# A ring of three row-number columns for the expert tiles, and two small score tiles moved to another group

### What does this kernel compute?

```python
mask = block_i >= block_j                       # blocks of 64
attn = softmax(where(mask, q @ k.T / 8, -1e9))  # (4, 8, 576, 576)
x = (attn @ v), reshaped to (2304, 512)
h = np.maximum(np.maximum(x @ w1, x @ w2), x @ w3)      # 512 -> 768
x = h @ w_out                                            # 768 -> 512
do_compute = x @ w_skip > 0
xc = x[do_compute]
e_idx = np.argmax(xc @ w_gate, axis=1)
for e in range(8):
    mask = e_idx == e
    h = np.maximum(xc[mask] @ w1[e], 0.0)                # 512 -> 1024
    y[mask] = gate_w[mask, None] * (h @ w2[e])           # 1024 -> 512
out[do_compute] = xc + y
```

### What does the change do?

Two things change. In attention the small tiles of blocks 1 and 0 leave the first group for the fourth, the units in which TensorE turns the probabilities are regrouped to match, the sums are taken in other groups, and the warm-up has 36 matmuls for 44. In the expert stage the two columns `rows_get` and `rows_put` become one ring of three columns: ScalarE fills a column once per tile, gather and put read the same one. ScalarE waits for a put's landing before it fills the column again. GpSimd's split of unit 3 also waits for VectorE's split of unit 2. Column numbers in GpSimd's indirect DMAs are picked by branches.

```diff
-TILES = [(None, b) for b in BOTH] + [(h, i) for i in (3, 2, 1) for h in range(2)]
+TILES = [(None, 8)] + [(h, i) for i in (3, 2) for h in range(2)] + [(0, 1), (None, 1), (1, 1), (None, 0)]
...
-GROUPS = [(0, 1, 2), (3, 4), (5, 6), (7, 8)]
-GROUP_END = [3, 5, 7, 9]
+GROUPS = [(0,), (1, 2), (3, 4), (5, 6, 7, 8)]
+GROUP_END = [1, 3, 5, 9]
...
-SUM_GROUPS = [(0, 3), (3, 5), (5, 9)]
+SUM_GROUPS = [(0, 1), (1, 3), (3, 9)]
...
-WARM = 44
+WARM = 36
...
-UNITS = [((0, 0, 4),), ((0, 4, 1), (1, 0, 1), (2, 0, 1)), ((3, 0, 4),), ((4, 0, 4),), ((5, 0, 3),), ((6, 0, 3),), ((7, 0, 2), (8, 0, 2))]
-UNIT_NORMED = [1, 3, 4, 5, 6, 7, 9]
+UNITS = [((0, 0, 4),), ((0, 4, 1),), ((1, 0, 4),), ((2, 0, 4),), ((3, 0, 3), (6, 0, 1)), ((4, 0, 3), (8, 0, 1)), ((5, 0, 2), (7, 0, 2))]
+UNIT_NORMED = [1, 1, 2, 3, 7, 9, 9]
...
+NRING = 3
...
-        rows_get = sb("rows_get", [P, 1], I32, tail)
-        rows_put = sb("rows_put", [P, 1], I32, tail)
+        rows_ring = sb("rows_ring", [P, NRING], I32, tail)
...
             def split_last_unit(i, sets):
+
+                third_split = known(pool, 3 * i + 3)
+                pool.wait_ge(slots_ready, 1)
+                pool.wait_ge(ex_lo, third_split)
                 pool.wait_ge(ex_hi, 4 * i + 4)
...
             def gather(i):
 
-                set_count = known(pool, i - 1)
-                pool.wait_ge(xg_zero, 1)
-                pool.wait_ge(get_set, set_count)
...
+                set_count = known(pool, i)
+
+                def from_slot(slot):
+                    pool.wait_ge(xg_zero, 1)
+                    pool.wait_ge(get_set, set_count)
+                    gather_from(slot)
+
+                in_slot(i, from_slot)
...
-                    pool.wait_ge(put_set, done)
-                    pool.wait_ge(slots_ready, 1)
-                    pool.wait_ge(y_done, done)
-                    put(1, rows_put)
...
+                        pool.wait_ge(slots_ready, 1)
+                        pool.wait_ge(y_done, done)
+                        put(1, rows_ring[:, slot:slot + 1])
...
-            def rows_for_gather(i):
+            def take_rows(i):
 
                 act.wait_ge(rows_in, 16 * i)
-                act.activation(rows_get[:], rows[:, ds(i, 1), 0:1].rearrange("p o c -> p (o c)"), ACT.Copy).then_inc(get_set, 1)
-
-            def rows_for_put(i):
-
-                act.wait_ge(y_out, 16 * i)
-                act.activation(rows_put[:], rows[:, ds(i, 1), 0:1].rearrange("p o c -> p (o c)"), ACT.Copy).then_inc(put_set, 1)
+                if not isinstance(i, int):
+
+                    act.wait_ge(y_out, 16 * (i - 2))
+                act.activation(rows_ring[:, ds(i % NRING, 1)], rows[:, ds(i, 1), 0:1].rearrange("p o c -> p (o c)"), ACT.Copy).then_inc(get_set, 1)
...
                     if not first:
                         x_hi(i + 1, turned_x)
                         keep_x(i + 1)
-                        rows_for_gather(i + 2)
+                        take_rows(i + 2)
                     act.wait_ge(g1_done, 2 * i + 2)
                     unit_hi(1, sets)
                     for u in range(2, 4):
                         act.wait_ge(g2_done, 2 * i + u - 1)
                         unit_hi(u, sets)
-                    if not first:
-                        rows_for_put(i)
```

More of the change, by code:

```diff
@@ L39 @@
 NBOTH = len(BOTH)
-QSLOT = [sorted(BOTH).index(b) for b in BOTH]
-TILES = [(None, b) for b in BOTH] + [(h, i) for i in (3, 2, 1) for h in range(2)]
+QSLOT = {b: sorted(BOTH).index(b) for b in BOTH}
+TILES = [(None, 8)] + [(h, i) for i in (3, 2) for h in range(2)] + [(0, 1), (None, 1), (1, 1), (None, 0)]
 KEYS = [BLOCK * (i + 1) if h is None else P * (i + 1) for h, i in TILES]
@@ L54 @@
 S_HALF = SEQ // 2
-S_COL = [0, S_HALF, S_BANK + S_HALF, 0, S_BANK, 0, S_BANK, 0, S_BANK]
-S_READY = [1, 1, 1, 2, 3, 4, 5, 6, 7]
-BANK_END = [3, 3, 3, 4, 5, 6, 7, 8, 9]
+S_COL = [0, 0, S_BANK, 0, S_BANK, 0, 2 * P, S_BANK, S_BANK + 2 * P]
+S_READY = [1, 2, 3, 4, 5, 6, 6, 7, 7]
+BANK_END = [1, 2, 3, 4, 5, 7, 7, 9, 9]
 NS = S_READY[-1]
-SUM_GROUPS = [(0, 3), (3, 5), (5, 9)]
+SUM_GROUPS = [(0, 1), (1, 3), (3, 9)]
 NSUM = len(SUM_GROUPS)
 MASKED = -8.0e9
-WARM = 44
+WARM = 36
 FILL = 15
@@ L338, in build @@
         get_set = sem("get_set")
-        put_set = sem("put_set")
         raw_in = [sem(f"raw_in{u}") for u in range(4)]
@@ L407, in unit_parts @@
                 last = PSTEP * 4 + 8 * BLOCK
-                return [(PT[:, :, last:last + BLOCK], turned(0, 1).rearrange("p (h q) -> p h q", h=2)),
-                        (PT[:, :, BLOCK:2 * BLOCK], turned(1, 1).rearrange("p (h q) -> p h q", h=2)),
-                        (PT[:, :, 0:BLOCK], turned(2, 1).rearrange("p (h q) -> p h q", h=2))]
+                return [(PT[:, :, last:last + BLOCK], turned(0, 1).rearrange("p (h q) -> p h q", h=2))]
             if u == 6:
@@ L416, in unit_parts @@
             dst = PT[:, h, P * i:P * i + n * PSTEP].rearrange("p (c s) -> p c s", s=PSTEP)[:, :, 0:P]
-            return [(dst, turned(0, n).rearrange("p (c q) -> p c q", c=n))]
+            parts = [(dst, turned(0, n).rearrange("p (c q) -> p c q", c=n))]
+            if n == 3:
+                block = TILES[UNITS[u][1][0]][1]
+                parts.append((PT[:, :, block * BLOCK:(block + 1) * BLOCK], turned(3, 1).rearrange("p (h q) -> p h q", h=2)))
+            return parts
         @block.sync
@@ L684, in _, with gather_from, in_slot, gather @@
                 pool.wait_ge(x_stored[tt], 32 * NB)
-            def gather(i):
-                set_count = known(pool, i - 1)
-                pool.wait_ge(xg_zero, 1)
-                pool.wait_ge(get_set, set_count)
+            def gather_from(slot):
                 pool.indirect_dma_start(
                     out=xg, out_offset=None, in_=x_rows,
-                    in_offset=bass.IndirectOffsetOnAxis(ap=rows_get[:, 0:1], axis=0),
+                    in_offset=bass.IndirectOffsetOnAxis(ap=rows_ring[:, slot:slot + 1], axis=0),
                     bounds_check=TOKENS - 1, oob_is_err=False,
                 ).then_inc(gathered, 16)
+            def in_slot(i, use):
+                if isinstance(i, int):
+                    use(i % NRING)
+                    return
+                not_first = known(pool, i % NRING)
+                second = known(pool, (i + 1) % NRING)
+                with pool.If(not_first):
+                    with pool.If(second):
+                        use(1)
+                    with pool.Else():
+                        use(2)
+                with pool.Else():
+                    use(0)
+            def gather(i):
+                set_count = known(pool, i)
[4 more added lines that the diff above has]
+                in_slot(i, from_slot)
             def gather_first():
@@ L740, in _, with put_slot @@
                 done = known(pool, i + 1)
-                odd = known(pool, i % 2)
-                with pool.If(odd):
-                    pool.wait_ge(slots_ready, 1)
-                    pool.wait_ge(put_set, done)
-                    pool.wait_ge(slots_ready, 1)
-                    pool.wait_ge(y_done, done)
-                    put(1, rows_put)
[L748 to L753, removed]
+                def put_slot(slot):
+                    odd = known(pool, i % 2)
+                    with pool.If(odd):
+                        pool.wait_ge(slots_ready, 1)
+                        pool.wait_ge(y_done, done)
+                        put(1, rows_ring[:, slot:slot + 1])
+                    with pool.Else():
+                        pool.wait_ge(slots_ready, 1)
+                        pool.wait_ge(y_done, done)
+                        put(0, rows_ring[:, slot:slot + 1])
+                in_slot(i, put_slot)
             all_sent = known(pool, 16 * n)
@@ L937, in _ @@
                 hidden_hi(0, hf)
[L938 to L941, removed]
+            take_rows(1)
             act.wait_ge(slots_ready, 1)
@@ L946, in _ @@
             new = act.value_load(tab_new[0:1, 1:2], min_val=0, max_val=1)
+            x_hi(1, psT[:, 0, :])
+            keep_x(1)
+            take_rows(2)
             def next_tile(i, new, sets, turned_x):
@@ L1328, in _ @@
                 dve.wait_ge(rows_in, 16 * i)
-                dve.wait_ge(put_set, i)
+                dve.wait_ge(get_set, i + 1)
                 combine(i, rows[:, ds(i, 1), 1:2].rearrange("p o c -> p (o c)"))
@@ L1335, in scores_both @@
             def scores_both(t):
[L1337 to L1343, removed]
+                for half in range(2):
+                    last = pe.matmul(psS[:, half, 0:S_HALF], qbd[t][:, QSLOT[8], :], kd[t][:, half * S_HALF:(half + 1) * S_HALF],
+                                     start=True, stop=True)
                 last.then_inc(s_done, 1)
@@ L1349, in scores_heads @@
                 for k in GROUPS[g]:
+                    if TILES[k][0] is None:
+                        pe.matmul(s_tile(g, k), qbd[t][:, QSLOT[TILES[k][1]], :], kd[t][:, 0:KEYS[k]], start=True, stop=True)
```

(3 more changed lines are left out.)

### What did one profiled run look like?

The page is one execution under the profiler, slowest core; times in us unless marked ns, Lnnn a source line. Parts: engine busy times, 40 slices in busy tenths (PEclk is TensorE's granted clock), DMA queues, the critical chain, the costliest instruction groups (busy, mean ns, idle before and its releaser), DMA issues.

```text
span 588.3 us, 12068 instructions
## 1 busy us (share of the span) xinstructions
PE 567.2 (96%) x3553; PEld 482.2 (82%) x3553; DVE 393.9 (67%) x1110; ACT 246.9 (42%) x631; POOL 252.4 (43%) x278
## 2 busy tenths in 40 slices
PE   8999999999999999999999999999999998997994
PEld 6667676767689989999998999999899876876873
DVE  5887878788752123883885587387469887584872
ACT  4666757676651121221212112111311452676771
POOL 4777686777752110220321131122122332285875
PEclk9999999999999999999999999999999999998997
DMA  6334445353405001002001000200203520999810
GB/s 174 102 117 131 129 112 149 91 159 98 110 26 172 1 37 72 2 2 107 2 1 72 36 0 10 97 0 0 92 16 117 223 73 6 380 418 406 302 46 19
DMA packets 32620, 60.39 MB, mean 103 GB/s; under 512 B 13821, under 2 KB 20093, under 8 KB 29392
## 3 DMA queue, kind: packets, MB, share of 16 engines
q1 hardware_dynamic: 30320, 57.51, 28.8%
q0 software_dynamic: 1856, 2.44, 1.3%
q10 hardware_dynamic: 416, 0.10, 0.1%
HBM read 50.36 MB, written 11.45 MB: 105 GB/s over the span
## 4 chain that ended last, share of the span: by engine, by line
PE 83%; ACT 6%; DMA 4%; issue 3%; DVE 1%; ACTq 1%; POOL 0%; POOLq 0%; SPq 0%; DVEq 0%
PE psS L1503 39%; PE psO L1386 8%; PE psT L1548 8%; PE psT L1407 7%; ACT prob L768 4%; PE psS L1548 4%; PE psS L1353 4%; PE psT L1574 4%; PE psS L1574 4%; DMA out<-yo,rows_put 3%; PE psS L1340 2%; PE psS L1343 1%; ACT wH L879 1%; PE psS L1569 1%; PE psO L1428 1%
## 5 line engine op out<-in xcount | busy, mean ns | idle before, releaser
L1503 PE MATMUL psS<-xsH,WH 128*128 128x384 f32 x432 | 145.9, 338 | 0.0
L1503 PE MATMUL psS<-xsH,WL 128*128 128x384 f32 x432 | 144.6, 335 | 0.0
L1503 PE MATMUL psS<-xsL,WH 128*128 128x384 f32 x432 | 144.5, 335 | 0.0
L662 POOL TENSOR_TENSOR hL<-hmax,hH 128x384 fp32r<-128x384 f32 x36 | 43.3, 1203 | 201.4 <-ACT hH L845 201.4
L1067 DVE SCALAR_TENSOR_TENSOR dot_junk<-xo,w9b 128x512 bf16<-128x512 f32 x135 | 98.5, 786 | 0.0
L595 POOL TENSOR_SCALAR prob<-prob,rinv 128x576 f32<-128x576 f32 (+2 forms) x144 | 81.9, 586 | 30.3 <-DVE rinv L991 30.3
L1503 PEld LDWEIGHTS psS<-xsH,WH 128*128 128x128 f32 x432 | 81.1, 188 | 0.7 <-DVE xsL L1014 0.3
L996 DVE TENSOR_REDUCE nmax<-psS 128x1 f32<-128x576 f32 (+2 forms) x144 | 66.3, 507 | 22.8 <-PE psS L1343 17.9
L1503 PEld LDWEIGHTS psS<-xsL,WH 128*128 128x128 f32 x432 | 81.2, 188 | 0.2
L1503 PEld LDWEIGHTS psS<-xsH,WL 128*128 128x128 f32 x432 | 81.1, 188 | 0.0
L768 ACT ACTIVATE prob<-psS,nmax 128x576 f32<-128x576 f32 (+2 forms) x144 | 76.7, 548 | 7.3 <-DVE nmax L996 7.1
(11 more groups left out here) (202 smaller groups left out, 908.4 us busy)
## 6 DMA issues: line engine op xcount, KB each, us to landing
raw<-wexp SPq DMA_DIRECT2D x24, 1024.0 KB, 9.6
wst<-wpack SPq DMA_DIRECT2D x16, 384.0 KB, 3.3
kraw<-kT SPq DMA_DIRECT2D x16, 288.0 KB, 3.1
out<-xo SPq DMA_DIRECT2D x18, 256.0 KB, 2.1
x_rows<-xo SPq DMA_DIRECT2D x18, 256.0 KB, 2.3
vd<-v_main SPq DMA_DIRECT2D x16, 256.0 KB, 3.0
qd<-qT SPq DMA_DIRECT2D x16, 192.0 KB, 2.8
w9b<-w SPq DMA_DIRECT2D x1, 2304.0 KB, 8.8
```

Source lines behind the costliest of these rows:

```text
L662: pool.tensor_tensor(hL[:, j, :], hmax[j % 2][:], f32(hH[:, j, :]), ALU.subtract).then_inc(h_lo, 1)
L1503: last = pe.matmul(psS[:, m, 0:TB], w_up(wb, m, kc, j), xb[:, kc, :], start=(kc == 0 and r == 0), stop=(kc == DC - 1 and r == 2))
```

### What were the times without the change?

| | before |
|---|---|
| time, median of 3 runs | 588.58 us (588.26 to 591.46) |
| the profiled execution's own time | 590.16 us |
| its span | 588.3 us |
| attention, to about 167.8 us | TensorE busy 163.14 of 167.80 |
| dense block, to about 498.2 us | TensorE busy 327.30 of 330.40 |
| expert tiles, to the end | TensorE busy 76.76 of 90.10, DMA share 0.65 |

### What happened to the run time?

Run time went up by 4.3%.

The changed kernel took 615.84 us, median of ten runs (613.76 to 617.51). The kernel before took 590.12 in ten runs beside and ahead of them. The ratio is 1.0429, with a 95% interval from 1.0399 to 1.0459: slower by 4.3%; it leaves out one slow execution of the kernel before (602.87 us). The profiled execution took 616.07 us by its own clock and its span is 613.9 us, 25.6 us longer than the span before.

The account below looks back on a forecast made before the run. Attention was taken as bound by TensorE, the expert stage as held by a loop from put to put. Terms: -3 + 15.2 + 0.5 = +12.7 us, giving 601 us, range 593 to 608.

Parts of the forecast that it names:

- attention: Attention stage: TensorE's waits for exponentials go, 2.3 us over 15 pairs, plus about 0.7 us from a shorter start: 3 us less.
- the loop: Expert stage: ScalarE's wait for the last put closes a put-to-put loop, 16.7 us a tile; three loops add 15.2 us.
- the put's landing: Expert-stage loop: time from a put's issue until it has landed, taken as 2.34 to 5.40 us.
- the other terms: Expert-stage loop: rows taken to relu done 5.96 us, VectorE's split 2.28, GpSimd's split 4.5, handing over 0.3.
- the first landing: Third expert tile: the put issued at 522.05 lands 8.64 us later, at 530.7, and ScalarE stands still until then.
- the end: End of the expert stage: the last gather also waits for a put ahead of the last store, 0.5 us more.
- The strongest way to the other side: Expert stage: puts land before ScalarE comes to the ring and its old wait is gone; only gains left, 584 us.

### Why was the prediction right in direction and too small?

**Right: the direction, and the mechanism of the main cause.** The forecast was 601 us, with 593 to 608 as the range, because a ring of three row-number columns makes ScalarE wait for the landing of the last put issued, ahead of converting weights. Measured were 615.84 us. The main cause is that wait: with a fourth column, so that ScalarE waits for the put one further back, and all else of the change kept, the kernel took 588.89 us. That is 27.0 us less (25.4 against the kernels before that ran beside the two). With the wait, ScalarE stood 27.2 us in the expert stage, tiles came 18.0 to 19.2 us apart, and TensorE was left idle for 14.5 us on weights. Without it they came 12.4 to 13.3 us apart. The 27.0 us are more than the 22.3 by which the expert stage grew over the kernel before, because the old pair of columns had a wait of its own for puts (TensorE idle 4.9 us behind it), which a ring of four also takes away.

**Wrong in sign: attention.** The forecast took 3 us off for attention: 0.16 us of waiting for exponentials in each pair, and a shorter start. Measured, the expert stage started 3.3 us later instead, so this step missed by 6.3 us. Of all steps it is the one that failed in direction, and it missed by most. The wait for exponentials did go (no line of TensorE waiting for them is left from 40 to 150 us), but a pair became longer, 10.37 us for 10.27 (13 pairs each, between the starts of the products with v). I looked at TensorE's one wait only, and not at what the moved tiles put into VectorE's list. The fourth group now has four exponentials, so its reciprocals wait longer, and the next copy for TensorE stands behind them in the list. VectorE also has a second copy in the fifth unit. For the steady pairs this is read from the trace and not shown by a run: with that copy put ahead of the reciprocals a pair became longer still, 10.64 us, as the reciprocals then came late for GpSimd. In the changed kernel's trace (timeline of a steady pair):

```profile
97.06 0.55 DVE L1011 TENSOR_SCALAR sums_eps<-sums 128x6 f32<-128x6 f32 x1 [1.00 <-ACT prob L795]
...
98.36 0.69 DVE L1024 COPY PT<-psT 128x512 f32<-128x512 f32 x1
...
99.10 0.86 PEld L1430 LDWEIGHTS psT<-ident,prob 128*128 128x128 f32 x8 [0.36 <-DVE PT L1024]
```

In the first pair the same order cost more. There is little other work for TensorE yet, so it stood for 2.0 us, and after that its clock fell (TensorE's timeline, and the windows with the granted clock third from the end):

```profile
14.46 1.67 PE L1430 MATMUL psT<-ident,prob 128*128 128x128 f32 x8 [1.99 <-POOL prob L596]
```

```profile
14.00:16.00 2.00, 1.54 (x8) 1.30 (x8) 1.67 (x3) 0.00 (x0) 2.00 (x5) 0.69 0.43 120
16.00:18.00 2.00, 2.00 (x7) 0.66 (x6) 0.00 (x0) 1.32 (x3) 2.00 (x3) 0.50 0.00 0
```

The profile names GpSimd's normalised tile as what came last. But VectorE's copy of the first unit ended at 14.31 and the turning began at 14.46, and with that copy moved ahead of the reciprocals the turning began at 12.89, so the copy was what held it. The first pair's product with v started 1.82 us later than before. Most of that goes with the clock and not with the idle time itself: with the attention part alone, on the old expert stage, TensorE stood for the same 2.0 us, the clock stayed at 1.00, and the product started 0.3 us later than before. The later pairs added 1.3 us, and the way into the dense block 0.5. Undoing the attention part on the ring of four gave 2.3 us back, in medians (588.89 to 586.58).

**Right in kind, too small in size: the loop.** A round goes from a put's landing over the column, the conversions, VectorE's split and GpSimd's split to the next put's landing. I forecast the rounds at 16.7 us and measured 56.0 us for three, 18.7 each. The missed term is the put's landing. I took it as 16.7 less 13.04 for the other terms, 3.7 us; in these three rounds it was 5.53, 5.84 and 4.62, 5.3 on average. The range I gave for it, 2.34 to 5.40, was read from puts of mixed kinds. The one of 2.34 us at the end had no weight loads beside it and moves only 0.04 MB, where these move 0.14, 0.12 and 0.24 MB. The one of 8.64 us, which I had used for the first landing, I left out of the range. The first two of the three had about 1.1 MB of weight loads beside them, from issue to landing. The third had none (DMA share 0.00 from 575 us to its issue), so there it was something else: its own instruction took 2.9 us and not 1.03, while VectorE was in the middle of a split (timeline):

```profile
582.24 2.68 DVE L1210 TENSOR_TENSOR wL<-raw,wH 128x2048 fp32r<-128x2048 f32 x1
582.94 2.89 POOL L737 DMA_INDIRECT out<-yo,rows_ring  x1 [0.17 <-issue]
```

The put's instruction ended 0.91 us after VectorE's split. With GpSimd's wait for VectorE's split taken out, the same put was issued at 582.44, ahead of VectorE's split at 584.18. Its instruction took 1.03 us, and it landed in 2.8 us, again with no loads, where the changed kernel needed 4.62. That is 1.9 us, and the forecast had no such term. In the first round the put's instruction was as long (2.90), but there it is not shown to have cost anything: with 1.03 us and somewhat more loads beside it, the same put took 6.9 us. The other terms came to 13.3 us against 13.04. In them the estimate of 4.5 us for GpSimd's split alone was good: 4.6 measured. The loop's excess is 5.9 us over three rounds.

**Too small: the end.** I had allowed 0.5 us for the last gather, which is put ahead of the last store in GpSimd's list and now waits for a put. From taking tile 7's column to the end of the span the changed kernel needs 26.2 us, against 22.5 before: 3.6 us. VectorE had the last result at 603.2, yet the store was issued at 607.63:

```profile
602.46 0.75 DVE L1304 SCALAR_TENSOR_TENSOR yo<-psT,rows,x_keep 128x512 f32 x1 [2.17 <-PE psT L1597]
603.42 0.20 ACT L958 ACTIVATE rows_ring<-rows  x1 [3.33 <-DMA out<-yo,rows_ring]
604.50 1.03 POOL L692 DMA_INDIRECT raw<-x_rows,rows_ring  x1 [2.59 <-ACT rows_ring L958]
607.63 1.02 POOL L737 DMA_INDIRECT out<-yo,rows_ring  x1 [2.10 <-issue]
```

The gather comes 1.1 us after the column, and after it GpSimd goes 2.1 us through register loads and branches before the store. Before, those ran under other work. With four columns the gather had gone out 1.9 us ahead of the store and nothing waited for it.

**The sum.** Three misses make up the gap between 12.7 us forecast and 25.6 us of span, to 0.1 us. The first is the stage's start with the first put, +3.8: attention's 6.3 us late, less 2.1 us because the first put landed in 6.56 us and not in 8.64, and a rest of -0.4. The others are the three rounds (+5.9) and the end (+3.1).

**The strongest way to the other side** was that puts land before ScalarE comes to the ring, with a time of 584. That did not happen: GpSimd issues the put only when its split is over, and ScalarE was at the ring 0.8 us before that in one round (its copy of x ended at 544.06, the put was issued at 544.89). With one more column, so that the put in question had landed, the kernel took 588.89, and 586.58 with the attention of before; the 584 counted 3 us of gain in attention, which did not come.

### What carries over to other kernels?

Count a ring's length from the slot's last reader to its landing, not to its issue, and then look at what stands behind the wait in that engine's list. Here three columns closed a loop through four engines and a DMA, and four columns opened it; the wait's place mattered less than its distance. When work is moved to another group, follow each engine's list for what now stands behind a later wait: a wait of 0.16 us that is read away on TensorE can come back as a copy that is late on VectorE. Price a DMA that sits in a loop by landings that were measured at the same size and beside the same loads, and look at how long its own instruction takes on the engine that issues it.

### What did the runs show of the hardware?

- After about 2 us of idle TensorE in the first pair, the granted clock fell to 0.50 (1.2 GHz) from 16 to 18 us in the changed kernel and with the ring of four. In the kernel with the attention part alone it stayed at 1.00 (2.4 GHz), with the same instructions in attention and the same idle time. The first down-projection started 1.5 us earlier there (212.71 against 214.23). So the fall is not a matter of the program alone. The windows of the attention part alone, the granted clock again third from the end:

```profile
12.00:14.00 2.00, 0.55 (x3) 0.09 (x1) 0.67 (x3) 1.40 (x9) 0.28 (x2) 1.00 0.76 241
...
16.00:18.00 2.00, 2.00 (x16) 1.26 (x14) 1.28 (x3) 1.51 (x4) 2.00 (x3) 1.00 0.00 0
```

- A put of 0.24 MB by GpSimd, with no weight loads beside it, landed in 2.8 us when its instruction took 1.03 us, and in 4.6 us when that took 2.89. In six traces the ten puts that were issued while a VectorE split ran have instructions of 2.89 to 3.07 us, and the other puts of the expert stage 1.02 to 1.04. A put of 0.12 MB with 1.05 MB of weight loads beside it took 5.84 us, its instruction 1.03. The Trainium skill, page "DMA: Bandwidth & Descriptors", section "Queues, rings and completion order", says that each DMA engine goes round its queues packet by packet. No run here changed the load alone, so it is not shown that this is why the landing stretches.
- GpSimd's split of 2048 columns took 4.6 us alone and 6.5 to 6.8 us where VectorE's 2.3 us split ran beside its start.
